# Reordering a chunked linear-attention loop: state update after the unit's outputs, transposes after the turn, state scaling on ScalarE

**Trace summary.** How to read it: one execution, slowest core, us unless ns; L and a number is a source line. 1 busy time by engine, 2 the same in 40 slices (tenths; PEclk the granted TensorE clock), 3 DMA queues, 4 the chain that set the end, 5 groups by cost and what they waited for, 6 DMA issues and landing times.

```text
span 873.0 us, 17172 instructions
## 1 busy us (share of the span) xinstructions
PE 835.8 (96%) x6425; PEld 792.0 (91%) x6425; DVE 558.7 (64%) x1065; ACT 280.0 (32%) x505; POOL 276.8 (32%) x263
## 2 busy tenths in 40 slices
PE   8899995699989999999999999999999999999995
PEld 5788884499989999999999999999999999999995
DVE  8999986757865665566556755675567556742332
ACT  1344443322323333333333333333333323333221
POOL 3222210179736041604150515051506050604001
PEclk9999997799999999999999999999999999999998
DMA  8899952500320041004100410031013001300000
GB/s 328 292 355 357 319 201 90 172 1 1 110 63 27 0 126 45 27 0 134 37 27 6 134 36 22 20 126 34 18 37 116 27 18 48 105 28 19 1 1 30
DMA packets 26001, 77.25 MB, mean 88 GB/s; under 512 B 3824, under 2 KB 10480, under 8 KB 23152
## 3 DMA queue, kind: packets, MB, share of 16 engines
q1 hardware_dynamic: 19440, 62.67, 20.8%
q0 software_dynamic: 3072, 9.44, 3.2%
q10 hardware_dynamic: 3456, 4.72, 1.5%
HBM read 67.38 MB, written 9.44 MB: 88 GB/s over the span
## 4 chain that ended last, share of the span: by engine, by line
PE 74%; DVE 6%; issue 2%; ACT 1%; DMA 0%; POOL 0%; POOLq 0%; DVEq 0%; ACTq 0%
PE ps_up L1634 44%; PE ps_acc L1634 27%; PE ps_turn_again L891 1%; DVE quick_at_row L829 1%; DVE u_low L1602 1%; DVE act_out L1599 1%; ACT u_high L1538 1%; PE ps_turn L1640 1%; PE ps_turn_again L911 0%; DVE act_out L1595 0%; PE ps_turn_again L771 0%; DVE quick_at_row L741 0%; DMA x_tok<-x_rows,slot_token 0%; PE ps_up L1640 0%; POOL x_tok L1493 0%
## 5 line engine op out<-in xcount | busy, mean ns | idle before, releaser
L1438 POOL TENSOR_TENSOR w_low<-w_raw,w_high 128x384 fp32r<-128x384 f32 x120 | 150.4, 1280 | 229.8 <-ACT w_high L1519 228.8
L1634 PE MATMUL ps_up<-z_high,gated_high 128*128 128x384 f32 x576 | 199.2, 346 | 0.2 <-DVE z_low L1590 0.2
L1634 PE MATMUL ps_up<-z_high,gated_low 128*128 128x384 f32 x576 | 195.5, 339 | 0.0
L1634 PE MATMUL ps_up<-z_low,gated_high 128*128 128x384 f32 x576 | 193.0, 335 | 0.0
L1538 ACT CAST u_high<-act_out 128x384 fp32r<-128x384 f32 x96 | 49.2, 513 | 190.9 <-DVE act_out L1599 190.9
L1634 PEld LDWEIGHTS ps_up<-z_high,gated_high 128*128 128x128 f32 x576 | 108.4, 188 | 0.6 <-issue 0.5
L1634 PEld LDWEIGHTS ps_up<-z_high,gated_low 128*128 128x128 f32 x576 | 108.5, 188 | 0.0
L1634 PEld LDWEIGHTS ps_up<-z_low,gated_high 128*128 128x128 f32 x576 | 108.3, 188 | 0.0
L1634 PE MATMUL ps_acc<-gated_high,u_high 128*128 128x384 f32 x288 | 97.6, 339 | 3.0 <-DVE u_low L1602 3.0
L1634 PE MATMUL ps_acc<-gated_high,u_low 128*128 128x384 f32 x288 | 97.1, 337 | 0.0
L1634 PE MATMUL ps_acc<-gated_low,u_high 128*128 128x384 f32 x288 | 97.0, 337 | 0.0
(11 more groups left out here) (179 smaller groups left out, 1467.6 us busy)
## 6 DMA issues: line engine op xcount, KB each, us to landing
w_raw<-in_experts SPq DMA_DIRECT2D x64, 384.0 KB, 3.0
qka_in<-in_qka SPq DMA_DIRECT2D x22, 1026.0 KB, 7.8
gated_raw<-in_gated SPq DMA_DIRECT2D x12, 576.0 KB, 6.8
v_in<-in_v SPq DMA_DIRECT2D x24, 192.0 KB, 7.0
x_rows<-y_rows ACTq DMA_DIRECT2D x24, 192.0 KB, 5.4
qka_in<-in_qka SPq DMA_DIRECT2D x2, 512.0 KB, 6.4
qka_in<-in_qka SPq DMA_DIRECT2D x1, 514.0 KB, 6.5
out<-o_tok,to_rows POOLq DMA_INDIRECT x24, 2.6
```

Source lines behind the costliest of these rows:

```text
L1438: part = pool.tensor_tensor(w.low[:, m % RING, cols], w.raw[:, m % RING, cols], w.high[:, m % RING, cols].bitcast(F32), ALU.subtract)
L1634: mm = pe.matmul(acc, lhs[a], rhs[b], start=(first and i == 0), stop=(last and i == 2))
```

**Starting point.**

| what | value |
| --- | --- |
| time, 3 runs | 874.03 us median (872.48 to 876.46) |
| profiled execution | 874.86 us, its span 873.0 us |
| mean granted TensorE clock | 0.984 |
| TensorE busy | 835.8 us (96%) |
| VectorE busy | 558.7 us (64%) |
| ScalarE busy | 280.0 us (32%) |
| GpSimd busy | 276.8 us (32%) |
| chain that ended last | PE 74%, of it 44% and 27% in two lines of the expert layers; DVE 6%; issue 2%; ACT 1% |

**Computes.**

```python
def _attn_ref(q, k, v, alpha):            # B, H, S, D = 4, 8, 768, 48
    for t in range(S):
        state = alpha[:, :, t, :, None] * state + einsum('bhd,bhe->bhde', k[:, :, t], v[:, :, t])
        y[:, :, t] = einsum('bhd,bhde->bhe', q[:, :, t], state)

x = y.transpose(0, 2, 1, 3).reshape(3072, 384)
# _moe_ref: logits = x @ w_gate (384x8); 8 experts of capacity 384, filled greedily by logit;
#           out[mask] = relu(x[mask] @ w1[e]) @ w2[e], hidden size 1024
# _moe2_ref: (silu(x @ w_gate) * (x @ w_val)) @ w_out, hidden size 1536
```

**Modification.**

- The unit's outputs are made in two parts. Those from the unit's own scores come first, then the update of the state, then those from the carried state. The wait for the carried state moves behind the first part.
- The transposes of the keys of unit u+2 come right behind the turn of unit u-1, ahead of the scores of unit u+2.
- VectorE only adds the update to the state, and now waits for the unit's outputs too. The scaling becomes four multiplications on ScalarE, with a scale per partition from a small tile (`ends`), which one more ScalarE operation makes.
- The update of unit 20 (the first of the last chunk) and what follows on it are left out.

The diff, without two declarations (the tile `ends` and the semaphore `ends_scaled`):

```diff
@@ -187,7 +189,7 @@
                 b, r = u % B, u % BUFFERS
                 if u >= B:
 
-                    dve.wait_ge(state_ready, u - 3)
+                    dve.wait_ge(ends_scaled, u - 3)
                     dve.wait_ge(q_ready, u - 3)
                 if u == 0:
                     dve.wait_ge(alpha0_in, 16)
@@ -238,12 +240,12 @@
 
                 u, b, c = unit(i, j)
                 dve.wait_ge(update_ready, u + 1)
+                dve.wait_ge(y_cols_ready, u + 1)
+                if u >= B:
+
+                    dve.wait_ge(state_ready, u - 3)
                 dve.tensor_tensor(state[b][:, :, :].rearrange("p a e -> p (a e)"), ps_state[:, 0:PAIRS * D],
                                   state[b][:, :, :].rearrange("p a e -> p (a e)"), ALU.add).then_inc(state_added, 1)
-                dve.wait_ge(state_added, u + 1)
-                end = decay[b][:, :, P:SEG].broadcast_to([P, PAIRS, D])
-                dve.scalar_tensor_tensor(out=state[b][:], in0=state[b][:], scalar=1.0 / DECAY_UNIT, in1=end,
-                                         op0=ALU.mult, op1=ALU.mult).then_inc(state_ready, 1)
 
             for u in range(2):
                 decays(u)
@@ -254,7 +256,7 @@
                 if u == 0:
                     dve.wait_ge(mask_in, 16)
                 mask_scores(u // B, u % B)
-                if 1 <= u <= UNITS - B + 1:
+                if 1 <= u <= UNITS - B:
                     advance((u - 1) // B, (u - 1) % B)
                 if u + 2 < UNITS:
                     undecays(u + 2)
@@ -326,8 +328,22 @@
                 act.wait_ge(y_copied, u + 1)
                 act.dma_start(x_rows[b, c], y_rows[b % 2][:]).then_inc(stored[b % 2], 16)
 
-            def step(i, j, first=False, ahead=True, split_after={1: 0, 3: 1}):
-
+            def end_scale(i, j):
+                u, b, c = unit(i, j)
+                act.wait_ge(decay_ready, u + 1)
+                act.mul(ends[j % 2][:], decay[b][:, :, P], 1.0 / DECAY_UNIT).then_inc(ends_scaled, 1)
+
+            def state_scale(i, j):
+                u, b, c = unit(i, j)
+                act.wait_ge(ends_scaled, u + 1)
+                act.wait_ge(state_added, u + 1)
+                for a in range(PAIRS):
+                    scaled = act.mul(state[b][:, a, :], state[b][:, a, :], ends[j % 2][:, a:a + 1])
+                scaled.then_inc(state_ready, 1)
+
+            def step(i, j, first=False, ahead=True, split_after={1: 0, 3: 1}, scaled=True, to_scale=True):
+                if scaled and not first:
+                    state_scale(i, j - 1)
                 y_cols_copy(i, j)
                 if not first:
                     y_copy(i, j - 1)
@@ -335,6 +351,8 @@
                     store(i, j - 1)
                 if ahead:
                     k_copy(i, j + 2)
+                if to_scale:
+                    end_scale(i, j)
                 if j in split_after:
                     w.split_gated_high(act, i - 1, split_after[j])
 
@@ -346,7 +364,7 @@
                 for j in range(B):
                     step(i, j)
             for j in range(B):
-                step(CH - 1, j, ahead=False, split_after={1: 0})
+                step(CH - 1, j, ahead=False, split_after={1: 0}, scaled=(j == 0), to_scale=False)
             act.wait_ge(y_turned, UNITS)
             lg_copy(CH - 1, B - 1, last_turned_out)
             y_copy(CH - 1, B - 1, last_turned_out)
@@ -354,7 +372,7 @@
 
         @block.tensor
         def _(pe):
-            def front(i, j, started=True, keys=True):
+            def scores_of(i, j, started=True):
 
                 u, b, c = unit(i, j)
                 if started:
@@ -368,22 +386,23 @@
                         mm = pe.matmul(ps_scores[j % 2][g][:, a * P:(a + 1) * P], k_und[j % 2][rows, a, :],
                                        q_dec[b][rows, a, :], start=True, stop=True)
                 mm.then_inc(scores_ready, 1)
-                if keys:
-                    if j > 0 or started:
-
-                        pe.wait_ge(k_tok_ready, u)
-                    else:
-                        pe.wait_ge(idt_in, 16)
-                    for a in range(PAIRS):
-                        tr = pe.transpose(ps_k[:, a * P:(a + 1) * P], k_und[j % 2][:, a, :], idt[:, :])
-                    tr.then_inc(kt_ready, 1)
-
-            def outputs(i, j, first_chunk=False):
+
+            def keys_of(i, j, started=True):
 
                 u, b, c = unit(i, j)
-                if not first_chunk:
-
-                    pe.wait_ge(state_ready, u - 3)
+                pe.wait_ge(k_ready, u + 1)
+                if j > 0 or started:
+
+                    pe.wait_ge(k_tok_ready, u)
+                else:
+                    pe.wait_ge(idt_in, 16)
+                for a in range(PAIRS):
+                    tr = pe.transpose(ps_k[:, a * P:(a + 1) * P], k_und[j % 2][:, a, :], idt[:, :])
+                tr.then_inc(kt_ready, 1)
+
+            def own_outputs(i, j, first_chunk=False):
+
+                u, b, c = unit(i, j)
                 pe.wait_ge(v_loaded[b], 16 * (c + 1))
                 pe.wait_ge(masked, u + 1)
                 for a in range(PAIRS):
@@ -391,12 +410,17 @@
                         h = 2 * a + g
                         mm = pe.matmul(ps_y_cols[HALF * g:HALF * g + D, a * P:(a + 1) * P], v_in[b][:, D * h:D * (h + 1)],
                                        scores[j % 2][:, h, :], start=(a == 0), stop=(first_chunk and a == PAIRS - 1))
-                if not first_chunk:
-                    for a in range(PAIRS):
-                        for g in range(2):
-                            rows = slice(HALF * g, HALF * g + D)
-                            mm = pe.matmul(ps_y_cols[rows, a * P:(a + 1) * P], state[b][rows, a, :],
-                                           q_dec[b][rows, a, :], start=False, stop=(a == PAIRS - 1))
+                if first_chunk:
+                    mm.then_inc(y_cols_ready, 1)
+
+            def carried_outputs(i, j):
+
+                u, b, c = unit(i, j)
+                for a in range(PAIRS):
+                    for g in range(2):
+                        rows = slice(HALF * g, HALF * g + D)
+                        mm = pe.matmul(ps_y_cols[rows, a * P:(a + 1) * P], state[b][rows, a, :],
+                                       q_dec[b][rows, a, :], start=False, stop=(a == PAIRS - 1))
                 mm.then_inc(y_cols_ready, 1)
 
             def update(i, j):
@@ -421,15 +445,20 @@
                 if not first:
 
                     pe.wait_ge(y_cols_copied, u)
-                outputs(i, j, first_chunk)
-                if ends:
-                    pe.wait_ge(state_ready, UNITS - B + 1)
-                    quick.turn_ends(pe)
+                own_outputs(i, j, first_chunk)
+                if not first_chunk:
+
+                    pe.wait_ge(state_ready, u - 3)
                 if updated:
                     if not first:
 
-                        pe.wait_ge(state_ready, u)
+                        pe.wait_ge(state_added, u)
                     update(i, j)
+                if not first_chunk:
+                    carried_outputs(i, j)
+                if ends:
+                    pe.wait_ge(state_added, UNITS - B)
+                    quick.turn_ends(pe)
                 if not first:
                     if not (isinstance(u, int) and u == 1):
 
@@ -437,8 +466,10 @@
                     else:
                         pe.wait_ge(turner_in, 16)
                     gate_and_turn(i, j - 1)
+                if keys:
+                    keys_of(i, j + 2)
                 if ahead:
-                    front(i, j + 2, keys=keys)
+                    scores_of(i, j + 2)
 
 
             def fill(count):
@@ -448,7 +479,8 @@
             pe.wait_ge(zeroed, 2)
             fill(WARMUPS)
             for j in range(2):
-                front(0, j, started=False)
+                scores_of(0, j, started=False)
+                keys_of(0, j, started=False)
                 fill(FILL[j])
             for j in range(B):
                 step(0, j, first=(j == 0), first_chunk=True)
@@ -456,7 +488,7 @@
                 for j in range(B):
                     step(i, j)
             for j in range(B):
-                step(CH - 1, j, ahead=(j < 2), keys=False, updated=(j == 0), ends=(j == B - 1))
+                step(CH - 1, j, ahead=(j < 2), keys=False, updated=False, ends=(j == B - 1))
             quick.spread_ends(pe)
             pe.wait_ge(y_cols_copied, UNITS)
```

More of the change, by code:

```diff
@@ L66, in attention @@
         state = [sb(f"state{b}", [P, PAIRS, D]) for b in range(B)]
+        ends = [sb(f"ends{r}", [P, PAIRS]) for r in range(2)]
         y_rows = [sb(f"y_rows{r}", [P, DM]) for r in range(2)]
@@ L112, in attention @@
         state_ready = sem("state_ready")
+        ends_scaled = sem("ends_scaled")
         lg_copied = sem("lg_copied")
```

**Forecast.** The prediction took TensorE as the bound in the loop and VectorE in the first chunk. Its terms, -1.3 us and -0.6 us, summed to -1.9 us, from 874.03 us to 872.1 us, range 869.4 to 875.3 us.

**After the run.** Run time went down by 0.73%.

| what | before | after |
| --- | --- | --- |
| time, median | 874.92 us (872.48 to 876.46, 4 runs) | 867.84 us (867.19 to 868.72, 4 runs) |
| profiled execution's span | 873.0 us | 865.3 us |
| TensorE busy | 835.8 us | 829.7 us |
| VectorE busy | 558.7 us | 551.8 us |
| ScalarE busy | 280.0 us | 301.2 us |

The ratio is 0.9927, with a 95% interval of 0.9901 to 0.9952. That is 7.1 us less, where 1.9 us were forecast.

A forecast was written before the change was run, and what follows sets the result against it.

The forecast's parts named there:

- The bound: In the loop TensorE is the bound at 5.37 us per unit; the 0.36 us VectorE loses is slack.
- The loop keeps its 5.37 us: In the loop no matmul is removed, only reordered, so the unit should keep its 5.37 us.
- the prediction's own 0.13 us: In the loop, outputs take 1.01 us before the carried-state group, 0.88 us before the update; difference expected to come back elsewhere.
- First chunk: In the first chunk VectorE is the bound; its state scalings, once 0.73 us and twice about 0.3 us, give about 1.3 us.
- Last chunk: In the last chunk one update is gone: 0.67 us less 0.07 us overlap, 0.6 us, counted fully because TensorE paces it.
- ScalarE's part: On ScalarE, four multiplications and one small operation add 1.0 us per unit; the outputs' copy has over 1 us of slack.
- The prediction's way to a slower kernel: In weight-splitting units, multiplications delay ScalarE's outputs' copy; TensorE waits about 0.4 us in 16 loop units: 6.4 us, 878.5 us.

**Why the prediction was wrong: six switches of tile shape became four, counted as unchanged.**

The change made the kernel faster by 7.1 us (874.92 to 867.84 us), where 1.9 us were forecast. The main cause is that TensorE loses 0.13 to 0.15 us wherever two neighbouring groups of matmuls take tiles of different shape (rows x columns) in its array. A unit is the work of attention for 128 tokens of one batch element; 16 of the 24 units run in a loop, between a first and a last chunk of four. The old order of a unit had six such places, the new one four. The loop's unit fell from 5.37 to 5.07 us, and 16 units make 4.8 us. With 1.05 us of the first chunk and 0.6 us of the last that is 6.5 us. Measured a second time, the change was 5.7 us below the kernel before (868.91 against 874.65 us), so either difference holds scatter: the stretch behind attention, which the change leaves as it is, took 731.4 to 734.2 us in the profiled executions.

- **The bound, right.** The prediction took TensorE for the bound in the loop and the scaling on VectorE for slack. With the scaling alone moved to ScalarE and the order kept, the loop's unit stayed at 5.37 us and the kernel took 873.29 us. With the new order and the scaling left on VectorE the unit was 5.07 us and the kernel 869.17 us. VectorE then had no slack left (5.05 us per unit), and behind unit 20 TensorE waited for it: that interval was 4.81 us, against 4.18 us with the scaling moved.
- **The loop keeps its 5.37 us, wrong.** The prediction saw that outputs followed by the update take 0.88 us to the next start, and followed by the carried outputs 1.01 us. It put this term at nothing, since "the other changes of operand shape are as many as before", and expected the 0.13 us to come back elsewhere. They weren't as many, and it didn't come back. In rows x columns of the array, the old order was 128x64 (own outputs), 64x64 (carried outputs), 128x64 (update), 128x128 (turn), 64x128 (scores), 128x128 (transposes) and round again, all six steps a change. The new one is own outputs, update, carried outputs, turn, transposes, scores, or 128x64, 128x64, 64x64, 128x128, 128x128, 64x128, with four. The prediction doesn't say how it counted. "As many as before" comes out if rows alone are looked at (128 or 48, four changes in either order), and then turn (128 columns) beside update (64 columns) and transposes (128) beside own outputs (48) are no changes. Counted, the prediction's own 0.13 us twice for 16 units would have given 4.2 us more, and a forecast near 868 us. The 0.15 us per switch lie on both sides of it: own outputs with the update behind them take 0.10 us less to the next start (1.01 to 0.91 us), and the update behind them 0.05 us less (0.60 to 0.55 us).
- **What shows the shape.** Put back alone, the transposes' move cost 0.15 us per unit (870.3 us), the update's move 0.15 us (871.42 us). With the new order and its waits untouched and the carried outputs computed over 128 rows instead of 48, which gives them the update's shape (and other values, so it serves for the time only), the unit fell from 5.07 to 4.93 us. Update and carried outputs taken in turns, six switches more, made it 5.87 us, 0.13 us for each. Turn and transposes taken in turns, which share a shape, didn't lengthen it (5.01 us). That the lost time is tied to the shape is shown; what the array does in it is not seen in a profile. The trace shows only a weight load that starts with its matmul instead of 0.1 us ahead of it. The Trainium skill, page "TensorEngine Tiling (Array Packing)", section "Key Properties", says that a change of tiling mode, and not just of the tile, drains TensorE. It gives no time for it. The runs agree: a change of shape cost 0.13 to 0.15 us, while the carried outputs, whose two heads lie in different tiles of one shape, take 1.01 us for all sixteen records.
- **First chunk, right in kind, 1.3 us against 1.05 us.** The intervals of units 1 to 4 fell from 15.43 to 14.38 us, with the scaling moved alone as with the whole change, and were 15.43 us again with the scaling back on VectorE. The prediction counted the slow one of the three scalings in full, 0.73 us, and 0.3 us for each of the others; the three intervals fell by 0.26 us there and by 0.39 and 0.40 us. A scaling's usual time is 0.36 us; the slow one ran at 25.37 us while GpSimd scaled queries (24.71 to 25.88 us). After the change the lengthening is found on the scan that took its place beside GpSimd:

```profile
24.46 1.18 POOL L290 TENSOR_TENSOR q_dec<-qka_in,decay 128x512 f32<-128x512 f32 x1
...
25.00 1.72 DVE L217 TENSOR_TENSOR_SCAN k_und<-qka_in,undecay_starts 128x512 f32<-128x512 f32 x1
```

The other such scans take 1.22 us, so some of the gain was given back. Both slow operations started while GpSimd was scaling queries. In the kernel before, a scan that had started first (10.13 us against GpSimd's 10.19 us) kept its usual time, and GpSimd's scaling took 2.14 us in place of 1.18 us. So the two engines seem to hold each other up, but no run tried it apart.

- **Last chunk, right.** The dropped update was forecast at 0.6 us. From unit 20 to the routing it was 0.61 us, and the interval behind unit 20 fell from 4.78 to 4.18 us. In the new order this needs the scaling off VectorE as well: with it back there the interval was 4.81 us.
- **ScalarE's part, right.** The prediction's way to a slower kernel was a late copy of the outputs behind the four multiplications. They take 1.01 us per unit and the small operation 0.21 us, more than the estimate of 1.0 us for all, yet TensorE waited for none of it: all loop units are alike within 0.01 us, those with a split of weights too.

**What to carry to other kernels.**

When small matmuls of several kinds follow each other on TensorE, write down the rows and the columns of the array that each group takes (here 48 counted as 64), and order the groups so that equal shapes stand together. Here each switch saved was worth 0.13 to 0.15 us of a 5 us unit, while the 0.36 us of work taken off VectorE per unit gained nothing in the loop. And when two rows of one profile give different times for the same group, that difference is the finding: explain it before it is set to zero.

**What the runs showed of the hardware that was not expected.**

- A switch of tile shape costs 0.13 to 0.15 us, about as much as two of the 0.06 us matmuls around it. The 0.13 us is measured for a change of rows alone. A change of columns alone lengthened the group ahead of it as much: the update takes 0.55 us ahead of a group where only the rows differ (128x64, then 64x64) and 0.55 us ahead of one where only the columns do (128x64, then 128x128), against 0.45 us with its own shape on both sides. The carried outputs take the same 1.01 us ahead of the update (only the rows differ) and ahead of the turn (both differ). Mixing the turn with the transposes, which have one shape but other banks and operands, cost nothing.
- Fewer, wider matmuls gained nothing: eight records with 112 columns of weights took 0.96 us, their loads alone busy for 0.93 us of it, and sixteen with 48 columns 0.91 us, each group with a change of shape ahead of it and none behind.
- Some of VectorE's consecutive operations start up to 0.1 us before the busy time of the one ahead ends. A unit whose busy times add up to 5.3 us (0.35 + 0.36 + 1.22 + 0.69 + 1.23 + 0.18 + 1.26) had an interval of 5.05 us.
